# Starting the splitting of the spatial weight after the first fold, in column pieces, in a three-stage mixer kernel

### What does this kernel compute?

```python
def reference(q, k, v, S1, S2, w_ch1, w_ch2, w_in, w_spatial, b_spatial, w_out):
    # 1. linear attention, per head: phi(x) is the outer product of S1 x and S2 x
    q_p, k_p = phi(q), phi(k)
    kv = einsum('bhsf,bhsd->bhfd', k_p, v)
    z  = sum(k_p, axis=2)
    x  = (q_p @ kv) / (q_p @ z + 1e-6)
    # 2. Fourier mixing, norm and MLP
    u  = x + real(fft(fft(x, axis=1), axis=2))
    un = (u - mean(u)) / sqrt(var(u) + 1e-6)
    x  = u + relu(un @ w_ch1) @ w_ch2
    # 3. gated spatial mixing
    h  = relu(x @ w_in)
    u, v = h[..., :512], h[..., 512:]
    vn = (v - mean(v)) / sqrt(var(v) + 1e-6)
    vs = einsum('ts,bsd->btd', w_spatial, vn) + b_spatial[None, :, None]
    return (u * vs) @ w_out
```

### What was edited?

GpSimd first waits for the first batch's fold. It then makes each full tile's low half in three subtractions over the column chunks instead of one over 1088 columns. The three subtractions for the first batch's u now stand after tiles 4, 5 and 6; before, two stood after tile 6 and the third after tile 7. (NT is 9.)

```diff
                 pool.wait_ge(w_rounded, n + 1)
                 if n < NT - 1:
-                    pool.tensor_tensor(w_lo[:, n, :], stage[:, n % 2, :], w_hi[:, n, :].bitcast(F32),
-                                       ALU.subtract).then_inc(w_rest, 1)
+                    for t0, tn in CHUNKS:
+                        last = pool.tensor_tensor(w_lo[:, n, t0:t0 + tn], stage[:, n % 2, t0:t0 + tn],
+                                                  w_hi[:, n, t0:t0 + tn].bitcast(F32), ALU.subtract)
+                    last.then_inc(w_rest, 1)
...
-            for n in range(NT - 2):
+            pool.wait_ge(folded, 1)
+            for n in range(5):
                 w_rest_of(n)
             u_rest(0, 0)
+            w_rest_of(5)
             u_rest(0, 1)
-            w_rest_of(NT - 2)
+            w_rest_of(6)
             u_rest(0, 2)
+            w_rest_of(7)
             pool.wait_ge(u_split, NC)
             w_rest_of(NT - 1)
```

### What did one profiled run look like?

How to read it: one execution, slowest core, us unless ns; L and a number is a source line. 1 busy time by engine, 2 the same in 40 slices (tenths; PEclk the granted TensorE clock), 3 DMA queues, 4 the chain that set the end, 5 groups by cost and what they waited for, 6 DMA issues and landing times.

```text
span 509.3 us, 6433 instructions
## 1 busy us (share of the span) xinstructions
PE 464.0 (91%) x2486; PEld 413.0 (81%) x2486; DVE 234.7 (46%) x489; ACT 197.9 (39%) x410; POOL 104.4 (21%) x89
## 2 busy tenths in 40 slices
PE   4917767899999999999999999999999999999997
PEld 4706456798799799898799799898799799889996
DVE  2592553846532355746532355746533255642100
ACT  4554354535531343435531334435531334542111
POOL 3265335423000002422000012422000011540000
PEclk9958586999999999999999999999999999999999
DMA  7734230100000400100000400100000000000000
GB/s 208 221 114 135 84 89 1 44 1 0 17 0 2 103 1 1 58 1 0 16 2 1 102 1 1 58 1 1 17 0 1 14 1 0 16 1 15 2 14 14
DMA packets 16355, 17.33 MB, mean 34 GB/s; under 512 B 9727, under 2 KB 13763, under 8 KB 16325
## 3 DMA queue, kind: packets, MB, share of 16 engines
q1 hardware_dynamic: 16325, 16.93, 11.5%
HBM read 14.70 MB, written 2.23 MB: 33 GB/s over the span
## 4 chain that ended last, share of the span: by engine, by line
PE 84%; DVE 6%; ACT 5%; POOL 2%; issue 1%; DMA 1%; SPq 0%; ACTq 0%
PE spatial L845 42%; PE hidden L845 21%; PE front L845 20%; POOL v_lo L278 1%; DMA stream<-qT 1%; DVE stream L669 1%; DVE stream L700 1%; ACT vn L439 1%; DVE early L679 1%; DVE stream L737 1%; ACT u_hi L407 0%; DVE stream L704 0%; DVE early L659 0%; ACT h_hi L417 0%; ACT v_hi L454 0%
## 5 line engine op out<-in xcount | busy, mean ns | idle before, releaser
L845 PE MATMUL spatial<-w_hi,v_hi 128*128 128x352 f32 (+1 forms) x384 | 133.4, 347 | 3.7 <-POOL v_lo L278 3.6
L845 PE MATMUL spatial<-w_hi,v_lo 128*128 128x352 f32 (+1 forms) x384 | 125.6, 327 | 0.0
L845 PE MATMUL spatial<-w_lo,v_hi 128*128 128x352 f32 (+1 forms) x384 | 125.4, 327 | 0.0
L845 PEld LDWEIGHTS spatial<-w_hi,v_hi 128*128 128x128 f32 x384 | 72.1, 188 | 12.0 <-POOL v_lo L278 5.2
L845 PEld LDWEIGHTS spatial<-w_lo,v_hi 128*128 128x128 f32 x384 | 72.3, 188 | 3.0
L845 PEld LDWEIGHTS spatial<-w_hi,v_lo 128*128 128x128 f32 x384 | 72.1, 188 | 0.0
L765 DVE TENSOR_TENSOR late<-spatial,late 128x352 f32<-128x352 f32 (+1 forms) x48 | 25.3, 534 | 73.3 <-ACT late L463 64.3
L258 POOL TENSOR_TENSOR u_lo<-stream,u_hi 128x352 fp32r<-128x352 f32 (+1 forms) x12 | 11.7, 977 | 219.2 <-ACT u_hi L407 219.2
L278 POOL TENSOR_TENSOR v_lo<-vn,v_hi 128x512 fp32r<-128x512 f32 x32 | 41.1, 1284 | 60.6 <-ACT v_hi L454 60.6
L463 ACT ACTIVATE late<-hidden 128x352 f32<-128x352 f32 (+1 forms) x48 | 22.7, 472 | 68.7 <-PE hidden L845 68.4
L744 DVE BATCH_NORM_STATS2 bst<-vn 128x6 f32<-128x512 f32 x36 | 24.9, 693 | 33.7 <-ACT vn L439 33.7
(11 more groups left out here) (160 smaller groups left out, 855.6 us busy)
## 6 DMA issues: line engine op xcount, KB each, us to landing
late<-wT SPq DMA_DIRECT2D x8, 544.0 KB, 3.5
early<-kT SPq DMA_DIRECT2D x4, 544.0 KB, 3.9
stream<-qT SPq DMA_DIRECT2D x4, 544.0 KB, 3.7
v_sb<-vN SPq DMA_DIRECT2D x8, 256.0 KB, 4.4
out<-late SPq DMA_DIRECT2D x8, 176.0 KB, 1.8
ds_sb<-dft_s SPq DMA_DIRECT2D x1, 1164.5 KB
out<-late SPq DMA_DIRECT2D x4, 192.0 KB, 1.9
late<-wT SPq DMA_DIRECT2D x2, 272.0 KB, 3.8
```

Source lines behind the costliest of these rows:

```text
L845: return nc.tensor.matmul(out, lhsT, rhs, start=start, stop=stop)
```

### How fast was the old version?

| | |
|---|---|
| median of 3 runs | 512.6 us (508.31 to 514.98) |
| the profiled execution, own time | 511.37 us |
| its span in the profile | 509.3 us |
| mean granted TensorE clock | 0.963 of full speed |
| busy in the span | PE 464.0 us (91%), DVE 234.7 (46%), ACT 197.9 (39%), POOL 104.4 (21%) |
| chain of waits, shares by engine | PE 84%, DVE 6%, ACT 5%, POOL 2% |
| granted clock, 28 to 46 us / 46 to 97 us / 97 to 125 us | 0.63 / 0.76 to 0.77 / 1.00 |
| TensorE busy, 28 to 46 us / 97 to 125 us | 7.5 of 18 us / 27.6 of 28 us |
| first batch: fold ends | 38.5 us |
| first batch: residual ends (u complete) | 56.3 us |
| first batch: second-layer matmuls of the third chunk start | 82.84 us |
| a 1088-column subtraction on GpSimd | 2.48 us |
| a tile's load, issue to landing, median | 3.5 us |

### Faster or slower?

New time over old: 1.0184, so slower.

| | before | changed |
|---|---|---|
| median | 511.15 us (508.31 to 514.98, 4 runs) | 520.85 us (520.24 to 521.21, 4 runs) |
| ratio | | 1.0184, 95% interval 1.011 to 1.0257 |
| profiled execution, own time / span | 511.37 / 509.3 us | 521.21 / 519.4 us |
| mean granted TensorE clock | 0.963 | 0.950 |

What follows compares the result with a forecast made beforehand. The change acts only in the first 95 us, before spatial matmuls fill TensorE, and shifts the rest equally: u complete 0.9 us earlier, later matmuls 0.2 us later after 2.9 of 3.1 us covered; net about 0, 512.5 us, range 508.5 to 516.5.

Steps and rivals of the forecast that it cites:

- Less contention: Up to the fold's end: without GpSimd's subtractions beside them, two multiplies save 1.2 and 2.0 us, the fold 2.3.
- The starved staging buffer: Before the second transform: tiles 0 and 1 leave late, tile 3 is rounded at 42.4 us, transform starts 45.7 instead of 43.5.
- The clock: TensorE's clock around the second transform: no cost in the main forecast; staying low longer belonged only to the slower case, 523 us.
- The 5.2 us gained there become 2.2 us lost: From fold to second transform: the fold's earlier end turns into a later transform start, 45.7 us instead of 43.5.
- keep it so: Tiles 4 and 5, standing before the sine copies, keep the 2.2 us loss as it is.
- unfavourable case: Slower side: late loads and roundings at five tiles, late bias loads, nothing returns, clock low longer: 523 us; slower chance 0.05.
- The residual: Before u is complete: GpSimd idle, so additions of 3.07 and 1.47 us instead of 0.79 each no longer occur; 3 us back.
- The bias rows behind tile 7: Before the next hidden blocks: bias rows land near 79.8 us; of 3.1 us delay 2.9 are covered, matmuls 0.2 us later.

### Why was the prediction wrong?

**The main cause.** The prediction was 512.5 us (508.5 to 516.5), no change; the kernel took 520.85. The change costs 9.7 us, and the largest part of it, 5.5 us, comes from TensorE running the first batch's second transform at 1.2 GHz: its 24 matmul rows took 5.80 us in the kernel before, at a granted clock of 1.00, and 11.29 us in the changed one, at 0.50. With 35 matmuls that compute nothing put into TensorE's two idle stretches ahead, and every wait of the change left in place, the rows took 5.80 us at 1.00 again (in the fastest execution, the one with a trace) and the kernel 513.23 instead of 520.85 us. 2.0 us over the kernel before stay (ratio 1.0042, 1.0001 to 1.0083), and that may be too little for the rest of the change: with the extra matmuls the clock was higher behind the completed u as well (0.93 instead of 0.75 in the kernel before, 16.0 us instead of 18.5 to GpSimd's subtraction of u's last piece), and the kernel before wasn't run with them. Beside the slow transform, the two traces show a net 1.3 us lost by the later start and 1.4 us lost at a lower clock among the first subtractions of v; 2.5 us more, in the start and in the long rest of the kernel, may be chance.

**Less contention: right.** The prediction had the fold end 5.2 us earlier, because VectorE's operations with two inputs in SBUF would no longer wait for GpSimd. It was 5.5 us, which is also what the three savings it named (1.2, 2.0 and 2.3 us) add up to: the second half of the fold took 0.72 us instead of 3.00, the last multiply ahead of it 0.52 instead of 2.55. The Trainium skill says in "SBUF — State Buffer", section "Who interferes with whom", that the two engines share a port pair which is held as an exclusive lock. By that rule the trace agrees: each held operation before ended 0.4 to 0.6 us behind the subtraction beside it.

**The starved staging buffer: right, a little too small.** The prediction had tile 3 rounded at 42.4 us and the second transform start at 45.7, 2.2 us later than before. With the execution's 1.4 us of late start taken off, it was 41.8 and 46.3 us, so 2.7 us later.

**The clock: the step that failed.** "The 5.2 us gained there become 2.2 us lost" and the tiles "keep it so": with these the prediction carried the late start straight through to the completed u, and so left the transform at its length of before, 5.80 us. That row was measured at 2.4 GHz, which the engine had reached during the first transform, running into the second with a gap of 0.7 us. By the prediction's own numbers TensorE was idle for some 7 us just ahead of it, and the trace of the kernel before has a clock of 0.50 in its idle stretch from 30 to 38 us. The term measured 11.3 us; with it the prediction's sum gives 518.0 us instead of 512.5. A clock that stays low was named for the unfavourable case only. In "TensorE: Matmul & The Clock Gate", section "What's actually happening", the Trainium skill says that the default state is throttled "and activity releases the throttle". The 35 matmuls bear that out: the clock was 1.00 from 38 us to the end of the second transform. The second transform doesn't: it kept the engine busy for 11.29 us and the clock stayed at 0.50.

**The residual: half right.** 3 us were to come back, since GpSimd would be idle during it. Only 1.4 came back: the last addition took 2.34 us, because GpSimd began u's first piece at 62.10 us and tile 5 at 63.05, beside it. With the transform at full clock this meeting is gone too (0.81 us).

**The bias rows behind tile 7: small, as said, but only against the kernel before.** The prediction expected 0.2 us. From GpSimd's subtraction of u's last piece to the matmuls of the third chunk's second layer it was 8.75 us instead of 8.06, and to the first subtraction of v 18.0 instead of 18.4. ScalarE idled 3.49 us for the bias rows; what covered that in the comparison is VectorE's addition of 2.32 us beside the bias subtraction in the kernel before. With the wait alone, whole tiles and the old order, neither happened, and the stretch to the first subtraction of v took 14.4 us.

**The three parts of the change.** The wait alone made the kernel 5.6 us slower (516.24), the pieces and the new order without the wait 6.9 us (517.61). The two add up to more than 9.7 us, since both lose the same thing once: the transform took 11.29 and 10.70 us. What the full change loses beyond the wait alone lies for the most part in the stretch with the late bias rows (18.0 instead of 14.4 us, one execution each); no run put those rows back alone. The wait does it with 6.6 us of idle time. The pieces do it with 0.8: they let VectorE in between, which brings the fold forward and tile 3 back, until a copy of the transform stands behind tile 3's rounding. Seven extra matmuls in that idle time brought 517.61 back to 510.92 us; some 2 us of that lie behind the completed u (16.4 us instead of 18.5), so a small cost of the pieces and the order isn't ruled out.

**What else the wait costs.** With ScalarE's copies moved ahead of tiles 2 to 6 the transform started 7.6 us earlier and ran at full clock, but the kernel still took 517.36 us: u's rounding then stood behind tile 6, whose load waits for the buffers that GpSimd freed late, at 61.28 us against 61.50.

### What carries over to other kernels?

A matmul's duration belongs to the clock that it was measured at: when a change puts TensorE to waiting ahead of a group, price the group at 1.2 GHz too before calling the waiting cheap. Holding back an engine that frees a staging buffer also holds back everything that an in-order engine does behind the next loads; list those instructions before counting the contention that goes away. A gain can be lost to a gap of under 1 us as well as to one of 7.

### What did the runs show of the hardware?

- Idle time of 0.81 and 0.68 us before the second transform went with a lost clock: without the wait, the clock stood at 0.92 on average from 41.0 to 44.2 us and at 0.53 from 44.2 to 55.1, and the transform took 10.70 us. With seven extra matmuls and 0.31 us idle in place of the two gaps it took 5.80 us at 1.00.
- A transform that began at the low clock, or lost it as it began, didn't get it back: 11.29 us busy at 0.50 in the changed kernel, 10.70 us at 0.53 without the wait.
- One program's executions can lie in two groups on one chip: with 26 extra matmuls, and 1.50 and 0.68 us of idle time left, seven took 510.4 to 513.2 us and three 519.5 to 520.2 us. The one with a trace, of the slower group, ran the transform at 0.52; that the faster ones ran it at the high clock isn't shown.
- GpSimd's subtraction of 1088 columns took 2.48 us whole and 2.77 us in three pieces. VectorE's operation beside it was held for the whole of the one (3.00 us), but got in between the pieces of the other (1.44 us).
